# A rebuilt lead-in of the attention stage, with 32 matmuls of zeros on TensorE ahead of its first transposes and scores

**Trace summary.** How to read it: one execution, slowest core, us unless ns; L and a number is a source line. 1 busy time by engine, 2 the same in 40 slices (tenths; PEclk the granted TensorE clock), 3 DMA queues, 4 the chain that set the end, 5 groups by cost and what they waited for, 6 DMA issues and landing times.

```text
span 971.5 us, 15365 instructions
## 1 busy us (share of the span) xinstructions
PE 941.3 (97%) x5392; PEld 788.7 (81%) x5392; DVE 507.8 (52%) x889; ACT 361.0 (37%) x778; POOL 343.0 (35%) x250
## 2 busy tenths in 40 slices
PE   2899999999999999999999999999999999999998
PEld 1788888888877789888888888888888888888886
DVE  4789889898973524233233233234434454444441
ACT  2778878787772211111110110110111243333332
POOL 5565756556402641500500500600774522222200
PEclk9999999999999999999999999999999999999999
DMA  4233323333230120100200100100111011000001
GB/s 124 62 90 96 85 76 91 82 91 85 73 103 1 65 66 1 66 1 1 65 1 1 65 1 0 43 0 0 43 46 41 0 22 23 22 22 22 22 22 44
DMA packets 32130, 42.78 MB, mean 44 GB/s; under 512 B 5728, under 2 KB 20448, under 8 KB 32096
## 3 DMA queue, kind: packets, MB, share of 16 engines
q1 hardware_dynamic: 32096, 42.32, 15.6%
HBM read 28.74 MB, written 4.72 MB: 34 GB/s over the span
## 4 chain that ended last, share of the span: by engine, by line
PE 93%; DVE 2%; issue 1%; DMA 1%; ACT 1%; POOL 1%; SPq 0%; POOLq 0%; DVEq 0%
PE ps L1065 30%; PE ps L1100 15%; PE ps L1163 10%; PE ps L1002 9%; PE ps L1047 8%; PE ps L1138 8%; PE ps L1029 8%; PE ps L973 2%; PE ps L1148 2%; DMA raw_w<-in_moe_w_out 1%; DMA g_sb<-in_moe_g_ln 0%; DVE qT L791 0%; POOL x_lo L654 0%; DVE nmax L817 0%; POOL w_lo L549 0%
## 5 line engine op out<-in xcount | busy, mean ns | idle before, releaser
L1065 PE MATMUL ps<-x_hi,w_hi 128*128 128x512 f32 (+1 forms) x480 | 177.1, 369 | 0.2 <-POOL w_lo L549 0.2
L1065 PE MATMUL ps<-x_lo,w_hi 128*128 128x512 f32 (+1 forms) x480 | 176.7, 368 | 0.0
L1065 PE MATMUL ps<-x_hi,w_lo 128*128 128x512 f32 (+1 forms) x480 | 176.6, 368 | 0.0
L884 DVE TENSOR_TENSOR hid<-ps,sig 128x512 f32<-128x512 f32 (+1 forms) x60 | 38.3, 638 | 234.7 <-PE ps L1065 206.8
L733 ACT ACTIVATE sig<-ps 128x512 f32<-128x512 f32 (+1 forms) x60 | 33.3, 555 | 295.0 <-PE ps L1065 295.0
L1002 PE MATMUL ps<-kT,qT 128*128 128x288 f32 (+2 forms) x672 | 124.9, 314 | 7.8 <-ACT prob L694 5.1
L817 DVE TENSOR_REDUCE nmax<-ps 128x1 f32<-128x576 f32 x144 | 108.7, 755 | 26.8 <-PE ps L1002 22.9
L593 POOL TENSOR_SCALAR w_hi<-raw_w 128x1024 fp32r<-128x1024 f32 x15 | 41.3, 2777 | 210.5 <-PE ps L1100 210.5
L694 ACT ACTIVATE prob<-ps,nmax 128x576 f32<-128x576 f32 x128 | 94.2, 739 | 51.5 <-DVE nmax L817 50.1
L1002 PEld LDWEIGHTS ps<-kT,qT 128*128 128x128 f32 x672 | 96.0, 194 | 16.9 <-issue 7.4
L1065 PEld LDWEIGHTS ps<-x_hi,w_hi 128*128 128x128 f32 x480 | 90.5, 189 | 16.1 <-issue 0.9
(11 more groups left out here) (109 smaller groups left out, 1638.6 us busy)
## 6 DMA issues: line engine op xcount, KB each, us to landing
kT<-kT SPq DMA_DIRECT2D x30, 288.0 KB, 4.0
raw_k<-in_k SPq DMA_DIRECT2D x16, 288.0 KB, 2.8
raw_q<-in_q SPq DMA_DIRECT2D x16, 288.0 KB, 3.1
out_y<-y_sb SPq DMA_DIRECT2D x36, 128.0 KB, 2.3
v_sb<-in_v SPq DMA_DIRECT2D x64, 64.0 KB, 2.3
raw_w<-in_moe_w_gate SPq DMA_DIRECT2D x6, 512.0 KB, 3.7
raw_w<-in_moe_w_val SPq DMA_DIRECT2D x6, 512.0 KB, 4.7
raw_w<-in_moe_w_out SPq DMA_DIRECT2D x6, 512.0 KB, 6.4
```

What stands on the lines that cost most here:

```text
L884: nc.vector.tensor_tensor(hid[:, f, 0:n], gv_ps[f][1][:, 0:n], sig[:, f, 0:n], ALU.mult).then_inc(hid_ready, 1)
L1065: last = nc.tensor.matmul(in_parts(gv_ps[f][n][:, 0:size(c)], c), w, x, start=m == 0, stop=m == len(todo) - 1)
```

**Old kernel.**

- median of 3 runs: 970.41 us (969.49 to 973.93)
- profiled execution: 973.27 us, its span 971.5 us
- TensorE busy: 941.3 us (97% of the span)
- VectorE / ScalarE / GpSimd busy: 507.8 / 361.0 / 343.0 us
- TensorE's mean granted clock: 0.998
- chain that ended last: TensorE 93%
- TensorE busy in 0 to 10 us, 10 to 20, 20 to 30, 30 to 40: 0.00, 2.86, 6.20, 8.53 us
- TensorE busy in 40 to 100 us: 60.00 us

**Task.**

```python
def rotate(x):                       # cos, sin: [576, 32]
    x1, x2 = x[..., :32], x[..., 32:]
    return concatenate([x1 * cos - x2 * sin, x1 * sin + x2 * cos], axis=-1)
scores = (1 / sqrt(64)) * matmul(rotate(q), rotate(k).transpose(0, 1, 3, 2))
attn = exp(scores - max(scores)); attn = attn / (sum(attn) + 1e-9)
x = matmul(attn, v)                  # -> [2304, 512] tokens
x = (sigmoid(x @ w_gate) * (x @ w_val)) @ w_out          # 512 -> 1536 -> 512
h = x @ w_in                                             # 512 -> 1024
solu = h * softmax(h)
y = layernorm(solu) * g_ln @ w_out2                      # 1024 -> 512
```

**Modification.** The lead-in is taken out of the pipeline's step -1 and written out by itself. Cos and sin are loaded once, for k; ScalarE makes those of q from them by a scaled copy. Cos and the identity are issued from ScalarE's queue, and the identity is used as it arrives, without a copy. VectorE rotates the first k, then slots 0 to 3 of the first q; GpSimd rotates slots 4 to 8 of it, and then the second k. The pieces of pair 0 have semaphores of their own, one count per part, and the copies and subtractions go part by part. Step 0 of the pipeline has orders of its own (`FIRST_PE`, `FIRST_ACT`, `FIRST_DVE`). VectorE clears 512 columns of a buffer that is free until pair 1, and TensorE multiplies them with one another into a PSUM bank that is free until the first product with v: 14 matmuls at its start, 4 behind the transposes of k, and 14 behind those of q.

```diff
-        eye_r = alloc(ctx, "eye_r", [P, P], F32R)
-        eye_f = eye_r[:].bitcast(F32)
+        eye_f = alloc(ctx, "eye_f", [P, P])[:]
...
+        FIRST_PE = ["S0", "S1", "S2", "k", "S3", "T", "S4", "S5", "q", "B1", "S6", "B0", "S7", "A3", "S8"]
+        FIRST_ACT = ["S0", "S1", "S2", "k", "S3", "T", "S4", "S5", "q", "S6", "B0", "S7", "A3", "S8"]
+        FIRST_DVE = ["S0", "S1", "S2", "S3", "k", "S4", "T", "S5", "S6", "q", "B1", "S7", "S8"]
+        Q0_FIRST = 4
...
+        LEAD = {"k": 0, "T": 1, "q": 2}
...
-        def pipeline(eng, order, item):
-
-            for step in range(2):
-                steps_of(order, step, item)
+        def pipeline(eng, order, item, first=None):
+
+            steps_of(first or order, 0, item)
+            steps_of(order, 1, item)
             with eng.Fori(1, PAIRS // 2 - 1) as j:
...
+        def of_keys(name, keys):
+
+            return hi_parts(name, tr_ps[LEAD[name]], 0, keys)[1 if name == "T" else 0:]
...
             load(0, k, raw_k, k_in, k_prod)
-            for t, x in zip((cos_k, sin_k), rope[2:]):
-                sp.dma_start(t[:].rearrange("p t d -> p (t d)"), x).then_inc(rope_k_in, 16)
+            sp.dma_start(sin_k[:].rearrange("p t d -> p (t d)"), rope[1]).then_inc(sin_in, 16)
             load(0, q, raw_q, q_in, q_prod)
-            for t, x in zip((cos_q, sin_q), rope[:2]):
-                sp.dma_start(t[:].rearrange("p t d -> p (t d)"), x).then_inc(rope_q_in, 16)
-
-            sp.dma_start(prob[0][:, 0:P], eye).then_inc(const_in, 16)
-            sp.dma_start(g_sb[:], g_ln).then_inc(const_in, 16)
             load(1, k, raw_k, k_in, k_prod)
+            sp.wait_ge(q0_prod, 3)
             load(1, q, raw_q, q_in, q_prod)
             load_v(0)
+            sp.dma_start(g_sb[:], g_ln).then_inc(g_in, 16)
             pipeline(sp, ["RK", "QN", "T", "VN"], step_in)
...
+            def first_q():
+
+                s = slice(Q0_FIRST, SLOTS)
+                dst, src = (x[:, s, :].rearrange("p t (e d) -> p t e d", e=2) for x in (rot_q, raw_q))
+                cos = cos_q[:, s, :].unsqueeze(2).broadcast_to([P, SLOTS - Q0_FIRST, 2, HALF])
+                pool.wait_ge(q_in, 16)
+                pool.wait_ge(cos_q_ready, 1)
+                nc.gpsimd.tensor_tensor(dst, src, cos, ALU.mult).then_inc(q_prod, 1)
+                pool.wait_ge(sin_q_ready, 1)
+                for half in range(2):
+                    a, b = half * HALF, (1 - half) * HALF
+                    nc.gpsimd.tensor_tensor(swp[:, s, a:a + HALF], raw_q[:, s, b:b + HALF], sin_q[:, s, a:a + HALF],
+                                            ALU.mult).then_inc(q_prod, 1)
+                pool.wait_ge(q_prod, 3)
+                nc.gpsimd.tensor_tensor(rot_q[:, s, :], rot_q[:, s, :], swp[:, s, :], ALU.add).then_inc(q_rot, 1)
...
-            for name, p in (("RQ", 0), ("RK", 1)):
-                item(name, p, -1)
+            first_q()
+            pool.wait_ge(sin_in, 16)
+            pool.wait_ge(cos_in, 16)
+            item("RK", 1, -1)
             pipeline(pool, ORDER_POOL, item)
...
+            def first_tables():
+
+                for src, dst, arrived, ready in ((cos_k, cos_q, cos_in, cos_q_ready), (sin_k, sin_q, sin_in, sin_q_ready)):
+                    act.wait_ge(arrived, 16)
+                    nc.scalar.activation(dst[:], src[:], ACT.Copy, scale=D ** -0.5).then_inc(ready, 1)
+
+            def first_hi(name, full, done):
+
+                act.wait_ge(full, 1)
+                for dst, src, rows in hi_parts(name, tr_ps[LEAD[name]], 0, kT):
+                    nc.scalar.activation(dst[rows], src[rows], ACT.Copy).then_inc(done, 1)
+
+            def first_swapped(name, done):
+
+                for n, (dst, src, rows) in enumerate(of_keys(name, kTs)):
+                    if name == "k":
+                        act.wait_ge(k0_lo, n + 1)
+                    nc.scalar.activation(dst[other_half(rows)], src[rows], ACT.Copy).then_inc(done, 1)
+
+            act.dma_start(cos_k[:].rearrange("p t d -> p (t d)"), rope[0]).then_inc(cos_in, 16)
+            act.dma_start(eye_f, eye).then_inc(eye_in, 16)
+            first_tables()
+            first_hi("k", k0_turned, k0_hi)
+            first_swapped("k", k0_swapped)
+            first_hi("T", t0_turned, t0_hi)
+            first_swapped("T", t0_swapped)
+            first_hi("q", q0_turned, q0_hi)
+            pipeline(act, ORDER_ACT, item, FIRST_ACT)
...
+            def first_rotation(raw, cos, sin, slots, tmp, arrived, cos_done, sin_done, rot, prod, done):
+
+                dst, src = (x[:, slots, :].rearrange("p t (e d) -> p t e d", e=2) for x in (rot, raw))
+                tmp = tmp[:].rearrange("p (t d) -> p t d", t=SLOTS)[:, slots, :]
+                n = slots.stop - slots.start
+                dve.wait_ge(arrived, 16)
+                dve.wait_ge(*cos_done)
+                nc.vector.tensor_tensor(dst, src, cos[:, slots, :].unsqueeze(2).broadcast_to([P, n, 2, HALF]),
+                                        ALU.mult).then_inc(prod, 1)
+                dve.wait_ge(*sin_done)
                 for half in range(2):
                     a, b = half * HALF, (1 - half) * HALF
-                    nc.vector.tensor_tensor(tmp[:, :, a:a + HALF], raw_k[:, :, b:b + HALF], sin_k[:, :, a:a + HALF],
-                                            ALU.mult).then_inc(k_prod, 1)
-                dve.wait_ge(k_prod, 3)
-                nc.vector.tensor_tensor(rot_k[:], rot_k[:], tmp, ALU.add).then_inc(k_rot, 1)
+                    nc.vector.tensor_tensor(tmp[:, :, a:a + HALF], raw[:, slots, b:b + HALF], sin[:, slots, a:a + HALF],
+                                            ALU.mult).then_inc(prod, 1)
+                dve.wait_ge(prod, 3)
+                nc.vector.tensor_tensor(rot[:, slots, :], rot[:, slots, :], tmp, ALU.add).then_inc(done, 1)
+
+            def first_lo(name, hi_done, lo_done):
+
+                for n, (dst, src, rows) in enumerate(hi_parts(name, tr_ps[LEAD[name]], 0, kT)):
+                    dve.wait_ge(hi_done, n + 1)
+                    nc.vector.tensor_tensor(dst[other_half(rows)], src[rows], dst[rows].bitcast(F32),
+                                            ALU.subtract).then_inc(lo_done, 1)
+
+            def first_swapped(name, swapped, lo_done):
+
+                for n, ((hi, src, rows), (dst, _, _)) in enumerate(zip(of_keys(name, kT), of_keys(name, kTs))):
+                    dve.wait_ge(swapped, n + 1)
+                    nc.vector.tensor_tensor(dst[rows], src[rows], hi[rows].bitcast(F32), ALU.subtract).then_inc(lo_done, 1)
             def qk_lo(name, p, step):
...
+            nc.vector.memset(kTT[1][:, 0:512].bitcast(F32), 0.0).then_inc(zeros_ready, 1)
             dve.sem_inc(hid_ready, GF)
             dve.sem_inc(h_ready, GF)
             dve.sem_inc(acc_done, KT)
-            first_k()
-            dve.wait_ge(const_in, 32)
-            nc.vector.tensor_copy(eye_r[:], prob[0][:, 0:P]).then_inc(eye_ready, 1)
             nc.vector.memset(rsum[:, :, :, 1:2], 1e-9).then_inc(eps_ready, 1)
             nc.vector.memset(prob_t[:, S:S + TAIL], 0.0).then_inc(tails_clear, 1)
             for u in range(2):
                 z = 2 * MAIN + TAIL
-                nc.vector.memset(qT[u][:, z:z + TAIL].bitcast(F32), 0.0).then_inc(eye_ready, 1)
+                nc.vector.memset(qT[u][:, z:z + TAIL].bitcast(F32), 0.0).then_inc(tails_clear, 1)
                 for h in range(2):
                     rows = slice((1 - h) * TAIL, (2 - h) * TAIL)
                     nc.vector.memset(v_sb[u][rows, 2 * MT + h, :], 0.0).then_inc(tails_clear, 1)
-            steps_of(ORDER_DVE, -1, lambda name, p, step: qk_lo(name, p, step) if name in PIECES else None)
+            first_rotation(raw_k, cos_k, sin_k, slice(0, SLOTS), x_f, k_in, (cos_in, 16), (sin_in, 16), rot_k, k_prod, k_rot)
+            first_rotation(raw_q, cos_q, sin_q, slice(0, Q0_FIRST), rrep, q_in, (cos_q_ready, 1), (sin_q_ready, 1),
+                           rot_q, q0_prod, q0_rot)
+            first_lo("k", k0_hi, k0_lo)
+            first_swapped("k", k0_swapped, k0_lo)
+            dve.wait_ge(t0_swapped, 1)
+            first_lo("T", t0_hi, t0_lo)
+            first_swapped("T", t0_swapped, t0_lo)
+            first_lo("q", q0_hi, q0_lo)
...
         @block.tensor
         def _(pe):
-            pe.wait_ge(eye_ready, 3)
-            pe.wait_ge(tails_clear, 5)
+            def turn_over(n):
+
+                for _ in range(n):
+                    nc.tensor.matmul(o_ps, kTT[1][:, 0:P], kTT[1][:, 0:512], start=True, stop=True)
+
+            pe.wait_ge(zeros_ready, 1)
+            turn_over(14)
+            pe.wait_ge(eye_in, 16)
...
+                if j == 0 and early(p, 1):
+                    pe.wait_ge(tails_clear, 7)
+                    pe.wait_ge(k0_lo, 4)
+                    pe.wait_ge(t0_lo, 3)
+                    pe.wait_ge(q0_lo, 2)
...
-            steps_of(ORDER_PE, -1, lambda name, p, step: qk_turn(name, p, step) if name in PIECES else None)
```

(76 more changed lines are left out.)

**Effect.** New time over old: 0.9918, so faster.

The changed kernel took 963.24 us (median of 4, 962.95 to 963.59) against 970.81 us before (median of 4, 969.49 to 973.93; the forecast starts from 970.41, the median of three of them): ratio 0.9918, 95% interval 0.9893 to 0.9942, so 7.6 us or 0.8% faster. The traced execution took 963.59 us, its span 961.8 us, TensorE's mean granted clock 0.996.

A forecast was written before the change was run, and what follows sets the result against it. The prediction took TensorE's waits ahead of the first scores, and VectorE and ScalarE up to pair 0's ninth tile, as the bound: 7.3 + 1.7 = 9 us, 970.4 - 9 = 961.4 us, range 958.0 to 965.4.

The forecast's parts named there:

- first step: From pair 0's ninth score tile, at 37.42 us, TensorE hardly waits again, so what that tile gains reaches the end.
- K's transposes: Lead-in: k's data still arrives at about 5.4 us, and its transposes start at about 7.8, not 10.6.
- the term that was mis-sized: Lead-in up to the first scores: these come at about 14.4 us instead of 21.66, 7.3 us earlier.
- The second term: Pair 0, first scores to ninth tile, 15.8 us before: TensorE's quick rate gives only about 1.7 us more.
- The forecast's remark: Pair 0, first scores to ninth tile: VectorE and ScalarE (maxima, exponentials, pieces) bind more than TensorE.
- what the forecast said of them: Lead-in: first 14 zeros may bring the quick rate; the last 14 then take 3.3 us, ending before q's last piece.
- The feared outcome: Lead-in: later loads, slow last zeros (about 7 us), scores at 17 or later; about 968 us. Within 0.5%: 0.10; slower: 0.03.

**Why the prediction was right, and where its account was not.**

The main cause of the measured 7.6 us is the rebuilt work ahead of the first scores: loads, rotations, transposes and pieces. The changed kernel without a single matmul of zeros took 963.6 us, with them 963.2, before 970.8. Without the zeros and with the old orders of the engines in pair 0 it took 962.9 (0.9911 of the kernel before). So the whole gain is there without either; what zeros or new orders add or cost to it, the runs cannot tell from nothing.

- The forecast was 961.4 us, 9 us less, within 958.0 to 965.4. Measured: 963.24, 7.6 us less. The forecast's first step, that a gain at the ninth score tile of pair 0 reaches the end, held: the tile came 8.0 us earlier. Single executions add to it what a wait late in attention takes (last point): the two traced ones differ by 9.7 us.
- K's transposes were forecast at 7.8 us and started at 7.66. That the two agree is in part luck: k's data was expected at 5.4 and its first product started at 4.54, 0.9 us earlier, while the rotation of k took 3.0 us instead of the 2.3 before. In the kernel without zeros, where the last sum of the rotation ran undisturbed, they started at 6.95. Of the 2.9 us that the transposes gained, the identity's path is 2.1 by itself: changed alone in the kernel before, it moved the transposes from 10.59 to 8.49, the first scores from 21.66 to 19.57, and the time to 968.8. Of the 6.4 us at the first scores, 2.9 are there when k's transposes start, and 3.5 lie behind them: from them to the first scores it took 11.1 us before and 7.6 in the changed kernel, where q's transposes follow at 9.98 (17.84 before) and the pieces are made part by part. Which of these edits is worth how much of the 3.5 us no run shows.
- First scores were forecast at 14.4 and came at 15.24: the gain there was 6.4 us, not 7.3. This is the term that was mis-sized: from k's transposes to the first scores the forecast had 6.6 us, and it took 7.6. The forecast overlooked that VectorE, which makes k's pieces, first rotates part of q, and that its operations and GpSimd's hold one another up. The addition that ends k's rotation, 576 columns, took 0.76 us alone and 1.44 while GpSimd's product ran; where VectorE's began first, GpSimd's took 1.40 instead of 0.87. Hence VectorE's pieces of k began at 9.95, 1.6 us after ScalarE's first copy had begun. With q rotated on VectorE alone they began at 8.94 and the first scores at 14.23, close to the forecast. The Trainium skill (GPSIMD Engine Reference, Key points) says that GpSimd's SBUF interfaces are shared with VectorE, with contention against VectorE's instructions that have two SBUF inputs; the trace agrees, as both were such operations.
- The second term, 1.7 us between first scores and ninth tile from TensorE's quick rate, had the right size (14.2 us against 15.8) and the wrong reason, so that its size is luck. TensorE was at the slow rate for half of that stretch: its granted clock was 1.2 of 2.4 GHz from 17 to 24 us, after an idle stretch of 1.4 us and at the start of a second. Kept quick with 28 more matmuls of zeros, the kernel took 962.7 us and the ninth tile came at 29.33 instead of 29.41. Without any zeros the stretch took 14.7 us, as it did in another execution of the same lead-in with all its zeros: the zeros' part can't be told from scatter. That the rest, 1.1 us, is due to the new orders of the engines is only half shown: the old orders without zeros took 15.5 us there, but their time was 962.9, no worse. The forecast's remark that VectorE and ScalarE bind this stretch more than TensorE fits the new orders (TensorE's matmuls are 2.8 us of the chain of waits there), not the kernel before (10.4 of 15.8 us).
- The zeros did what the forecast said of them: the first 14 brought TensorE to the quick rate (k's transposes 0.63 us, not 1.08), and the last 14 took 3.46 us and ended 1.4 before the first scores. They were worth little because TensorE is not what the lead-in waits for: VectorE is busy for 10.2 of the 10.6 us from 4.5 to 15.1. In the kernel before, whose orders let ScalarE copy the pieces of pair 1 ahead of an exponential, 64 matmuls of zeros alone took it to 966.6 us, 4.4 less, of which 2.2 show at the ninth tile. With the old orders in the rebuilt lead-in the kernel took 960.9 us with the 32 zeros and 962.9 without; the intervals of the two overlap, so that the zeros are worth something there is possible and not shown.
- The feared outcome (later loads, and the last zeros at the slow rate holding the scores to 17 us, for about 968 in all) did not occur: the loads landed 0.9 us earlier (the first rotation at 4.54, not 5.46), and the last zeros ran quick. Even at the slow rate, with the first 14 left out, they took 5.1 us, held the first scores to 15.9, and the time was 962.7.
- Some of what separates single executions lies far behind the lead-in, and the forecast, which had TensorE hardly waiting there, did not count it: VectorE waits near the end of attention for the first weights of the gated block (3.3 us in the traced execution before, 2.7 after), and TensorE behind it (2.1 and 1.5). With the two copies moved two score tiles later these waits were gone, the stretch from the ninth tile to the gated block took 262.2 us instead of 263.9 (266.1 before), and the kernel took 962.1.

**What to carry to other kernels.**

Ahead of a warm-up of TensorE, find the engine that the stretch waits for: here it was VectorE, and 32 matmuls of zeros gave nothing that could be measured (0.4 us by the medians) where the shorter chain of loads, rotations and pieces gave seven; in the kernel before, where transposes stood on the chain, zeros alone brought the ninth tile 2.2 us forward and the time down by 4.4. Sharing an operation between VectorE and GpSimd can take longer than VectorE alone: with q given back to VectorE it was through 1.0 us earlier, with more than twice the columns, and so were the first scores. (The kernel's time, 962.1 instead of 963.2, is too close to show it by itself.) A forecast that adds up single operations has to ask of each which other engine runs beside it. A wait for a load in front of work that another engine needs belongs as late as its user allows.

**What the runs showed of the hardware that I had not expected.**

- TensorE is slow at the start although its granted clock is recorded as 1.00. Without zeros, 8 score matmuls of 288 columns took 2.26 us at a recorded 1.00; with zeros ahead 1.29; and after a fall to a recorded 0.50, 2.26 again. The Trainium skill (TensorE: Matmul & The Clock Gate, "What's actually happening") states it so: "the default state is throttled, and activity releases the throttle." The durations agree; the record at the start does not show it, so the rate there has to be read from the durations. For the same reason a mean clock of 1.000, as in the kernel without zeros, does not mean that TensorE was quick.
- After the first release the falls are recorded, and they came behind short idle stretches: 1.4 us idle, 1.3 us of matmuls, and the fall came half a us into the next idle stretch, at 17 us. With the last zeros only, it came just before 25 us instead, behind idle stretches of 1.2, 0.5, 1.2 and 1.1 us.
- The same kernel can fall in one execution and not in the next. With the old orders and 32 zeros, one execution at a mean clock of 0.996 took 963.5 us, three without a fall 960.6 to 961.2. With the changed kernel's lead-in the fall came at 17 us in one traced execution and after 23 us in another, whose code differs only in work that comes more than 200 us later.
